# A position-bias stage that evaluates its first layer once per distance and row, and stores its rows skewed

## The chip, the cores and the metric

The kernel runs on one core of a Trainium2 chip. The metric is the device time of one execution in microseconds; the time before is the median of three executions. Engines are named as in the profile: PE is TensorE's matmul, PEld its weight load, DVE is VectorE, ACT is ScalarE, POOL is GpSimd, SP is SyncE (here it only issues DMAs, and issues all of them).

## What is computed

Attention with a learned bias on the scores, then a dense MLP and a soft mixture of experts. Only the bias concerns this case:

```python
pos = np.arange(S)                                   # S = 576, 8 heads, 32 hidden units
rel = (pos[:, None] - pos[None, :]).astype(np.float32)
psi_rel = np.log1p(np.abs(rel))
psi_i = np.log1p(np.maximum(pos[:, None].astype(np.float32), 1.0))
x = (psi_rel / psi_i)[..., None]
h = np.maximum(x @ w1 + b1, 0.0)                     # first layer, 32 units
bias = h @ w2                                        # second layer, 8 heads
scores = scores + bias.transpose(2, 0, 1)[None]      # the same for all 4 batches
```

The kernel takes the factor 1/psi_i out of the ReLU: a row i needs relu(u(d) + b1 psi_i) for the distances d = |i - j|, where u(d) = w1 log1p(d) does not depend on the row.

## The kernel before

**Stages.** The bias stage (class BiasStage) makes the bias of all 576 x 576 positions for 8 heads and writes it to the DRAM tensor bias_rows (10.6 MB). The attention stage follows: 16 units (a pair of heads and a batch) of 9 tiles of scores, each with its bias loaded back from bias_rows into ak.bias, pair by pair of heads. Then come the MLP and the experts. The first loads for attention and the MLP (qk_raw, v, w_in) are issued while the bias stage runs or right behind it.

**The bias stage** has 36 steps (STEPS_A) of 16 rows (ROWS_A). A step s holds 4 hidden tiles c of 128 partitions; partition group g of 32 in tile c holds the 32 hidden units of row 16s + 4c + g. Each tile is 576 columns wide, one for each position j. Its input is a window of the table u, which is laid out as a two-sided ramp of distances, 1152 columns wide and shifted by one column from group to group, so that window(s, c) (L423) begins at the column that fits the rows. The table arrives in two DMAs and is multiplied by w1 in two parts (L541).

Per step: DVE makes tile 0 (relu, L547), ACT tiles 1 and 3 (L535), POOL tile 2 (floor_log, L477). PE multiplies each tile by w2s, 128 x 32 weights, into its own strip of 32 partitions of a PSUM tile res of 128 partitions (16 rows x 8 heads) x 576 columns, in two halves of 288 columns for two PSUM banks (heads, L495 to L511): 8 calls. The trace shows each f32 call as 2 matmuls and 2 weight loads; the four strips run beside each other, so a step is 4 rounds of 4 matmuls (two rounds for each half). DVE then moves res out of PSUM with a scale and an offset (move, L554), and SP stores the 288 KB to bias_rows (L446).

**What sets the order.** DVE's program is relu(s+2), move(s), for each s. The rings are 3 tiles of hidden values for DVE, 6 for ACT (three steps), 4 for POOL, 3 PSUM tiles, and 6 output tiles (OUT_RING), of which the last two lie in the attention buffer pt. A hidden tile is reused once PE's step is done (res_made), an output tile once its store has landed (stored). POOL also splits the queries and keys of attention's first unit between its steps: split_q_high after step 8, split_k_high after 14, split_k_low after 20 (L353), split_q_low after 26 (L363), and all four for the second unit right behind step 35. SP loads the finished bias tiles back behind the stores of steps 12, 20 and 28 and at the end (load_bias_pair, L312 to L324), v at steps 16 and 24, and the second qk_raw at step 20.

Of the kernel before, what the change touches and what calls it, by code (L numbers as in the profile page):

```python
# [19 lines left out]
F32 = mybir.dt.float32  # L20
# [6 lines left out]
P = 128  # L27
# [14 lines left out]
OUT_RING = 6  # L42
VECTOR_RING, SCALAR_RING, POOL_RING = 3, 6, 4
LATE_STEPS = 2

WINDOW_END = SEQ - GROUPS
TABLE_COLS = 2 * SEQ
TABLE_CUT = 512
# [263 lines left out]
def load_bias_pair(sp, ak, bias_flat, hp, t):  # L312

    rows = bias_flat.rearrange("h (i c) -> h i c", c=SEQ)
# [61 lines left out]
class BiasStage:  # L376
# [8 lines left out]
    def __init__(self, nc, ctx):  # L385
        sem = lambda name: ctx.enter_context(nc.semaphore(name))
        self.params_in = sem("params_in")
        self.table_in = [sem(f"table_in{k}") for k in range(2)]
# [8 lines left out]
    def place(self, nc, memory):  # L397
        sb = lambda name, shape: memory.enter_context(nc.sbuf_tensor(name, shape, F32))
        self.table = sb("log_table", [P, TABLE_COLS])
        self.u = sb("log_by_unit", [P, TABLE_COLS])  # L400
        self.vector_hid = [sb(f"vector_hid{k}", [P, SEQ]) for k in range(VECTOR_RING)]
        self.scalar_hid = [sb(f"scalar_hid{k}", [P, SEQ]) for k in range(SCALAR_RING)]
        self.pool_hid = [sb(f"pool_hid{k}", [P, SEQ]) for k in range(POOL_RING)]
# [5 lines left out]
        sb("to_attention", [P, 198])  # L409
# [8 lines left out]
    def place_out(self, nc, memory, attention):  # L418
        late = attention.pt[1][:].rearrange("p x k c -> p (x k c)")
        self.out_sb = [memory.enter_context(nc.sbuf_tensor(f"out_sb{k}", [P, SEQ], F32))[:] for k in range(OUT_RING - 2)]  # L420
        self.out_sb += [late[:, SEQ * k:SEQ * (k + 1)] for k in range(2)]

    def window(self, s, c):  # L423

        first = WINDOW_END - ROWS_A * s - GROUPS * c
        return self.u[:, first:first + SEQ]
# [3 lines left out]

    def tables_wait(self, eng, s, c):

        if WINDOW_END - ROWS_A * s - GROUPS * c < TABLE_CUT:
            eng.wait_ge(self.u_made, 2)
# [6 lines left out]
    def sync(self, sp, d, keep, ak):  # L441
        def store(s):

            sp.wait_ge(self.moved, s + 1)
            rows = d.bias.rearrange("h (i c) -> i h c", c=SEQ)
            sp.dma_start(rows[ROWS_A * s:ROWS_A * (s + 1)], self.out_sb[s % OUT_RING]  # L446
                         ).then_inc(self.stored[s % OUT_RING], 16)

        sp.dma_start(self.params[:], d.small).then_inc(self.params_in, 16)
        for k, cols in enumerate((slice(TABLE_CUT, TABLE_COLS), slice(0, TABLE_CUT))):  # L450
            sp.dma_start(self.table[:, cols], d.table[:, cols]).then_inc(self.table_in[k], 16)
# [20 lines left out]
    def gpsimd(self, pool, ak):  # L472
        def floor_log(s):
            self.tables_wait(pool, s, 2)
            if s >= POOL_RING:
                pool.wait_ge(self.res_made, s - POOL_RING + 1)
            pool.tensor_scalar(self.pool_hid[s % POOL_RING][:], self.window(s, 2), LARGEST,  # L477
# [17 lines left out]
    def tensor(self, pe):  # L495
        def heads(s):
# [27 lines left out]
    def scalar(self, act):  # L524
# [4 lines left out]
        for s in range(STEPS_A):  # L529
            for c in (1, 3):  # L530
                n = 2 * s + c // 2
                self.tables_wait(act, s, c)
                if n >= SCALAR_RING:
                    act.wait_ge(self.res_made, (n - SCALAR_RING) // 2 + 1)
                act.activation(self.scalar_hid[n % SCALAR_RING][:], self.window(s, c), ACT.Relu,  # L535
                               bias=self.shift[:, self.row_col(s, c)]).then_inc(self.hid_by_scalar, 1)

    def vector(self, dve):
        def make_u(k, cols):
            dve.wait_ge(self.table_in[k], 16)  # L540
            dve.tensor_scalar(self.u[:, cols], self.table[:, cols], self.w1_col, None, ALU.mult).then_inc(self.u_made, 1)  # L541

        def relu(s):
            self.tables_wait(dve, s, 0)
# [18 lines left out]
        make_u(0, slice(TABLE_CUT, TABLE_COLS))  # L563
# [1199 lines left out]
```

## Time and profile before

| | us |
|---|---|
| median of three executions | 814.58 (814.2 to 816.38) |
| the profiled execution | 814.53 |
| its span in the profile | 812.8 |
| first hidden tile starts / last move of the bias stage ends | 5.24 / 61.4 |

The profile is one execution. Its span runs from the first to the last instruction; 1.7 us lie outside it. A row of the timeline gives start, duration, engine, line, operation and how many instructions are merged in it; the windows give the busy time of each engine in a stretch, the granted clock of TensorE, the mean busy share of the 16 DMA engines, and what they moved. A duration runs from an instruction's start to its end, and neighbours on one engine overlap by some tens of ns, so that the distance of two starts is the cost of one in a row of them. Most of the span (about 750 us) belongs to later stages, where the change does nothing of its own.

### The profile page before, as it was taken

The page shows a single profiled execution, that of the slowest core. Times are in us where ns is not written, and L with a number is a line of the kernel's source. Part 1 is how long each engine was busy: PE and PEld are TensorE (multiplying, and loading weights), DVE is VectorE, ACT ScalarE, POOL GpSimd, SP SyncE. Part 2 cuts the span into 40 slices and gives each one's busy share as a digit, 9 for nine tenths or more (in the row PEclk, how much of TensorE's full clock was granted, in tenths as well). Part 3 has the DMA queues.
Part 4 walks back from the last instruction along what each step waited for, and adds up shares of the span by engine and source line. Part 5 has one row for each costly group of instructions (what it writes and reads, how often), then busy time and mean ns, then how long its engine had stood idle before and what let it go on. Part 6 is the DMA issues. An engine that isn't in the chain of part 4 may idle for free. (4 is left out here: it accounts for less than half of the span.)

```text
span 812.8 us, 13708 instructions
## 1 busy us (share of the span) xinstructions
PE 773.9 (95%) x5264; PEld 628.1 (77%) x5264; DVE 465.0 (57%) x957; ACT 315.4 (39%) x654; POOL 176.8 (22%) x112
## 2 busy tenths in 40 slices
PE   6889999999999999999999999999999999998976
PEld 3337878787877777889999999899999999985334
DVE  7997767767676776776533534444454353345133
ACT  7976565656664765433211211211121121123122
POOL 6675445534553350010100100100010000000000
PEclk9999999999999999999999999999999999999985
DMA  6899544236225301520100100010000007783998
GB/s 190 257 322 328 217 165 150 78 136 225 77 106 183 121 25 53 186 49 1 39 1 1 31 11 0 1 40 1 1 0 1 1 1 258 257 297 122 335 349 273
DMA packets 52480, 99.26 MB, mean 122 GB/s; under 512 B 6208, under 2 KB 22336, under 8 KB 50368
## 3 DMA queue, kind: packets, MB, share of 16 engines
q1 hardware_dynamic: 52416, 98.39, 36.5%
q8 instruction: 42, 0.69, 0.4%
q14 instruction: 22, 0.18, 0.1%
HBM read 82.97 MB, written 15.41 MB: 121 GB/s over the span
## 5 line engine op out<-in xcount | busy, mean ns | idle before, releaser
L1023 ACT ACTIVATE g_hi<-g 128x384 fp32r<-128x384 f32 x96 | 50.4, 525 | 303.3 <-DVE g L988 303.3
L984 DVE TENSOR_SCALAR neg<-h,alpha 128x384 f32<-128x384 f32 x96 | 59.3, 617 | 181.6 <-PE h L949 181.4
L855 ACT ACTIVATE prob<-prob,nmax 128x576 f32<-128x576 f32 x128 | 98.7, 771 | 92.7 <-DVE nmax L805 92.6
L949 PE MATMUL h<-x_hi,w_in_hi 128*128 128x384 f32 x384 | 129.7, 338 | 0.0
L805 DVE CUSTOM_DVE_ANT_0 prob<-scores,bias 128x576 f32<-128x576 f32 x128 | 91.6, 752 | 66.7 <-PE scores L731 53.0
L949 PE MATMUL h<-x_hi,w_in_lo 128*128 128x384 f32 x384 | 129.1, 336 | 0.0
L949 PE MATMUL h<-x_lo,w_in_hi 128*128 128x384 f32 x384 | 129.0, 336 | 0.0
L964 PE MATMUL y<-w_out_hi,g_hi 128*128 128x512 f32 x288 | 112.6, 391 | 0.0
L964 PE MATMUL y<-w_out_lo,g_hi 128*128 128x512 f32 x288 | 112.1, 389 | 0.0
L964 PE MATMUL y<-w_out_hi,g_lo 128*128 128x512 f32 x288 | 112.1, 389 | 0.0
L731 PE MATMUL scores<-k_hi,q_st 128*128 128x288 f32 x336 | 96.5, 311 | 2.3 <-DVE nmax L805 2.3
L731 PE MATMUL scores<-k_lo,q_st 128*128 128x288 f32 x336 | 88.8, 293 | 0.0
L224 POOL TENSOR_TENSOR x_raw<-xx,x_raw 128x1536 f32<-128x1536 f32 x6 | 21.0, 3508 | 281.1 <-DVE x_lo L235 228.9
L743 PE MATMUL turn_bank<-consts,prob 128*128 128x128 f32 x512 | 72.8, 275 | 4.8 <-DVE pt L657 4.5
L731 PEld LDWEIGHTS scores<-k_hi,q_st 128*128 128x128 f32 x336 | 63.2, 188 | 17.2 <-issue 13.3
L949 PEld LDWEIGHTS h<-x_hi,w_in_hi 128*128 128x128 f32 x384 | 72.2, 188 | 4.1 <-issue 0.9
L949 PEld LDWEIGHTS h<-x_lo,w_in_hi 128*128 128x128 f32 x384 | 72.2, 188 | 3.2
L949 PEld LDWEIGHTS h<-x_hi,w_in_lo 128*128 128x128 f32 x384 | 72.2, 188 | 0.0
L770 PE MATMUL sums<-pt,v 128*64 128x320 f32 (+1 forms) x512 | 69.1, 412 | 1.1 <-DVE fifth L827 1.1
L743 PEld LDWEIGHTS turn_bank<-consts,prob 128*128 128x128 f32 x512 | 58.0, 141 | 12.3 <-ACT prob L855 9.9
L731 PEld LDWEIGHTS scores<-k_lo,q_st 128*128 128x128 f32 x336 | 63.4, 189 | 0.0
L964 PEld LDWEIGHTS y<-w_out_hi,g_lo 128*128 128x128 f32 x288 | 54.1, 188 | 11.6
(157 smaller groups left out, 1246.5 us busy)
## 6 DMA issues: line engine op xcount, KB each, us to landing
expert_weights<-moe_w_dram SPq DMA_DIRECT2D x22, 1024.0 KB, 7.7
qk_raw<-qk_dram SPq DMA_DIRECT2D x16, 1184.0 KB, 5.9
expert_weights<-moe_w_dram SPq DMA_DIRECT2D x16, 512.0 KB, 9.0
bias_rows<-out_sb SPq DMA_DIRECT2D x24, 288.0 KB, 4.1
v<-v_dram SPq DMA_DIRECT2D x16, 320.0 KB, 3.0
bias<-bias_rows SPq DMA_DIRECT2D x16, 288.0 KB, 3.2
x_raw<-inverses SPq DMA_DIRECT2D x12, 384.0 KB, 5.0
out_dram<-xx SPq DMA_DIRECT2D x18, 256.0 KB, 3.2
```

The costliest lines, as they stand in the source:

```text
L224: pool.tensor_tensor(keep.x_raw[0][:], keep.chunk(m), keep.x_raw[1][:], ALU.mult).then_inc(keep.x_scaled, 1)
L731: last = pe.matmul(self.scores[n % 2][:, half, place], ak.q_st[j][:, first:first + P], part[:, x, cols], start=i == 0, stop=i == len(parts ...
L743: last = pe.transpose(self.turn_bank[n % 2][:, kt, :], prob[:, first + P * kt:first + P * kt + P], keep.ident)
L770: last = pe.matmul(self.sums[TAIL * x:TAIL * (x + 1), 0:count], v[:, block, :], moving, start=kt == 0, stop=kt == K_TILES)
L805: dve.tensor_tensor_reduce(out=self.prob_of(s).rearrange("p (a b) -> p a b", a=2), in0=self.scores[n % 2][:, :, 0:HALF], in1=ak.bias[:, s] ...
L855: act.activation(self.prob_of(s), self.prob_of(s), ACT.Exp, bias=self.nmax[:, k:k + 1], scale=-1.0, accum_out=keep.total[:, u % 2, col:col ...
L949: last = pe.matmul(self.h[n % 3][:, 0:MLP_CHUNK], weights.in_tile(part, f, kt), x[:, kt, :], start=kt == 0 and x is keep.x_hi and part is ...
L964: last = pe.matmul(self.y[t][:], part[n % 3][:, P * t:P * t + P], weights.out_tile(w, f), start=f == 0 and part is self.g_hi and w is weig ...
L984: dve.tensor_scalar(self.neg[n % 2][:], bank, 0.0, keep.alpha[:, f:f + 1], ALU.min, ALU.mult).then_inc(self.neg_made, 1)
L1023: act.activation(self.g_hi[n % 3][:], self.g[n % 2][:], ACT.Copy).then_inc(self.g_hi_made, 1)
```

## The change

The table becomes one-sided: u(d) for d = 0 to 576, the same in all groups, 577 columns, in one DMA and one multiplication. A step's hidden tiles hold relu(u(d) + b1 psi_i) for the distances d = 0 to reach(s) - 1 only, where reach(s) = max(c + 1, 592 - c) and c = 16s + 15 is the step's centre: 577 columns at step 0, 305 at step 17, 304 at step 18, 576 at step 35. PE reads the same tile twice: backward (a step of -1) for the result columns up to the centre, forward behind it. The result is 592 columns wide (SPAN), for all 16 rows with the same centre, and each row's 576 wanted columns lie at another place in it. The place is set right by the store: bias_rows has a pitch of 608 elements for a row (ROW_PITCH), and row i of a step is written from element 1 + i of its row on, so that the wanted columns of each row begin at element 16; load_bias_pair reads from there. The halves are 296 columns, and the half that holds the centre is done in two runs: 12 calls in a step in place of 8. The output ring has 7 tiles in place of 6, each 592 wide; two of them are placed with the stage's own buffers.

```diff
-OUT_RING = 6
+OUT_RING = 7
-WINDOW_END = SEQ - GROUPS
-TABLE_COLS = 2 * SEQ
-TABLE_CUT = 512
+SPAN = SEQ + ROWS_A
+ROW_PITCH = SEQ + 2 * ROWS_A
+TABLE_COLS = SEQ + 1
...
-    rows = bias_flat.rearrange("h (i c) -> h i c", c=SEQ)
+    rows = bias_flat[:, 0:SEQ * ROW_PITCH].rearrange("h (i c) -> h i c", c=ROW_PITCH)[:, :, ROWS_A:ROWS_A + SEQ]
...
-    def window(self, s, c):
-
-        first = WINDOW_END - ROWS_A * s - GROUPS * c
-        return self.u[:, first:first + SEQ]
+    def centre(self, s):
+
+        return ROWS_A * s + ROWS_A - 1
+
+    def reach(self, s):
+
+        return max(self.centre(s) + 1, SPAN - self.centre(s))
+
+    def runs(self, s, half):
+
+        first, last = SPAN // 2 * half, SPAN // 2 * (half + 1)
+        turn = min(max(self.centre(s) + 1, first), last)
+        return [(cols, falling) for cols, falling in ((slice(first, turn), True), (slice(turn, last), False))
+                if cols.stop > cols.start]
+
+    def distances(self, hid, s, cols, falling):
+
+        c = self.centre(s)
+        if falling:
+            return hid[:, c + 1 - cols.stop:c + 1 - cols.start][:, ::-1]
+        return hid[:, cols.start - c:cols.stop - c]
...
-            rows = d.bias.rearrange("h (i c) -> i h c", c=SEQ)
-            sp.dma_start(rows[ROWS_A * s:ROWS_A * (s + 1)], self.out_sb[s % OUT_RING]
+            first, pitch = ROW_PITCH * ROWS_A * s + 1, ROW_PITCH + 1
+            rows = d.bias[:, first:first + ROWS_A * pitch].rearrange("h (i c) -> i h c", c=pitch)
+            sp.dma_start(rows[:, :, 0:SPAN], self.out_sb[s % OUT_RING]
...
-            pool.tensor_scalar(self.pool_hid[s % POOL_RING][:], self.window(s, 2), LARGEST,
+            pool.tensor_scalar(self.pool_hid[s % POOL_RING][:, 0:self.reach(s)], self.u[:, 0:self.reach(s)], LARGEST,
...
-                for c in range(GROUPS):
-                    last = pe.matmul(self.res[s % 3][HIDDEN * c:HIDDEN * (c + 1), half, 0:HALF], self.w2s,
-                                     hid[c][:, HALF * half:HALF * (half + 1)], start=True, stop=True)
+                for cols, falling in self.runs(s, half):
+                    at = slice(cols.start - SPAN // 2 * half, cols.stop - SPAN // 2 * half)
+                    for c in range(GROUPS):
+                        last = pe.matmul(self.res[s % 3][HIDDEN * c:HIDDEN * (c + 1), half, at], self.w2s,
+                                         self.distances(hid[c], s, cols, falling), start=True, stop=True)
...
-                act.activation(self.scalar_hid[n % SCALAR_RING][:], self.window(s, c), ACT.Relu,
+                act.activation(self.scalar_hid[n % SCALAR_RING][:, 0:self.reach(s)], self.u[:, 0:self.reach(s)], ACT.Relu,
...
-            dve.tensor_scalar(self.vector_hid[s % VECTOR_RING][:], self.window(s, 0), self.shift[:, self.row_col(s, 0)],
+            n = self.reach(s)
+            dve.tensor_scalar(self.vector_hid[s % VECTOR_RING][:, 0:n], self.u[:, 0:n], self.shift[:, self.row_col(s, 0)],
...
-                              self.res[s % 3][:, :, 0:HALF], self.row_scales[:, s:s + 1], self.rest[:], ALU.mult,
+                              self.res[s % 3][:, :, 0:SPAN // 2], self.row_scales[:, s:s + 1], self.rest[:], ALU.mult,
...
-        make_u(0, slice(TABLE_CUT, TABLE_COLS))
+        dve.wait_ge(self.table_in, 16)
+        dve.tensor_scalar(self.u[:], self.table[:], self.w1_col, None, ALU.mult).then_inc(self.u_made, 1)
...
-        make_u(1, slice(0, TABLE_CUT))
```

## Rows read from the trace of the kernel before

**Rows 1.** Groups by line, first 110 us: busy us, mean ns, idle before and its releasers.
```profile
L535 ACT ACTIVATE scalar_hid<-log_by_unit,shift 128x576 f32<-128x576 f32 x72 | 49.0, 762 | 7.6 <-PE res L509 4.5 <-DVE log_by_unit L541 3.0
...
L547 DVE TENSOR_SCALAR vector_hid<-log_by_unit,shift 128x576 f32<-128x576 f32 x36 | 26.6, 742 | 0.1
```
**Rows 2.** Timeline of ACT from 4 to 62 us: start, duration, merged count.
```profile
12.75 22.77 ACT L535 ACTIVATE scalar_hid<-log_by_unit,shift 128x576 f32<-128x576 f32 x34 [0.34 <-PE res L509]
```
**Rows 3.** Timeline of PE, 15 to 20 us: the first matmul of two steps.
```profile
15.78 0.40 PE L509 MATMUL res<-vector_hid,params 128*32 128x288 f32 x1 [0.15 <-issue]
...
17.11 0.40 PE L509 MATMUL res<-vector_hid,params 128*32 128x288 f32 x1 [0.15 <-issue]
```
**Rows 4.** Timeline of DVE from 12 to 62 us.
```profile
12.69 0.88 DVE L554 TENSOR_SCALAR out_sb<-res,params,rest 128x576 f32<-128x576 f32 x1 [0.48 <-PE res L509]
...
14.70 0.51 DVE L547 TENSOR_SCALAR vector_hid<-log_by_unit,shift 128x576 f32<-128x576 f32 x1
15.13 0.87 DVE L554 TENSOR_SCALAR pt<-res,params,rest 128x576 f32<-128x576 f32 x1
...
18.59 0.93 DVE L547 TENSOR_SCALAR vector_hid<-log_by_unit,shift 128x576 f32<-128x576 f32 x1
...
31.61 0.86 DVE L554 TENSOR_SCALAR pt<-res,params,rest 128x576 f32<-128x576 f32 x1
32.40 2.11 DVE L547 TENSOR_SCALAR vector_hid<-log_by_unit,shift 128x576 f32<-128x576 f32 x1
...
42.13 3.06 DVE L547 TENSOR_SCALAR vector_hid<-log_by_unit,shift 128x576 f32<-128x576 f32 x1
...
50.83 0.88 DVE L554 TENSOR_SCALAR out_sb<-res,params,rest 128x576 f32<-128x576 f32 x1 [0.35 <-DMA bias_rows<-out_sb]
...
52.05 0.87 DVE L554 TENSOR_SCALAR pt<-res,params,rest 128x576 f32<-128x576 f32 x1
...
58.47 0.61 DVE L547 TENSOR_SCALAR vector_hid<-log_by_unit,shift 128x576 f32<-128x576 f32 x1
...
59.78 1.65 DVE L554 TENSOR_SCALAR pt<-res,params,rest 128x576 f32<-128x576 f32 x2
```
**Rows 5.** Timeline of POOL from 4 to 62 us.
```profile
17.66 3.18 POOL L477 TENSOR_SCALAR pool_hid<-log_by_unit,floor 128x576 f32<-128x576 f32 x4
...
31.34 2.85 POOL L353 TENSOR_TENSOR k_lo<-qk_raw,k_hi 128x1152 fp32r<-128x1152 f32 x1
...
42.12 2.76 POOL L363 TENSOR_TENSOR q_st<-q_st,qk_raw 64x1216 fp32r<-64x1216 f32 x1
...
58.85 2.73 POOL L353 TENSOR_TENSOR k_lo<-qk_raw,k_hi 128x1152 fp32r<-128x1152 f32 x1
```
**Rows 6.** Timeline of PE behind the wait at 33 us: one matmul of some rounds.
```profile
36.70 0.69 PE L509 MATMUL res<-vector_hid,params 128*32 128x288 f32 x1
37.18 0.69 PE L509 MATMUL res<-vector_hid,params 128*32 128x288 f32 x1
...
39.87 0.41 PE L509 MATMUL res<-vector_hid,params 128*32 128x288 f32 x1
40.11 0.41 PE L509 MATMUL res<-vector_hid,params 128*32 128x288 f32 x1
```
**Rows 7.** Groups by line and shape, other sizes: busy us, mean ns.
```profile
L230 ACT ACTIVATE x_hi<-x_raw 128x1536 fp32r<-128x1536 f32 x6 | 8.9, 1475 | 0.0
L192 ACT ACTIVATE w_in_hi<-w_in_raw 128x1024 fp32r<-128x1024 f32 x8 | 8.4, 1047 | 0.0
```
**Rows 8.** The same view of DVE: the smallest tensor_scalar of its kind.
```profile
L561 DVE TENSOR_SCALAR shift<-params 128x144 f32<-128x144 f32 x1 | 0.3, 295 | 1.9 <-DMA params<-small_dram 1.9
```
**Rows 9.** Timeline of PE, 722 to 740 us: 128-column matmuls on four strips.
```profile
730.17 1.08 PE L1202 MATMUL bank<-x_raw,phi_tiles 128*32 128x128 f32 x32
```
**Rows 10.** Windows of 2 us: engines' busy us, PE clock, DMA share, GB/s.
```profile
24.00:26.00 2.00, 1.85 (x32) 0.81 (x24) 2.00 (x4) 2.00 (x4) 1.91 (x3) 1.00 0.77 235
...
46.00:48.00 2.00, 1.54 (x20) 0.59 (x16) 2.00 (x4) 1.41 (x2) 1.29 (x2) 0.62 1.05 398
```

More of the change, by code:

```diff
@@ L41 @@
 STEPS_A_TILE = P // ROWS_A
-OUT_RING = 6
+OUT_RING = 7
 VECTOR_RING, SCALAR_RING, POOL_RING = 3, 6, 4
 LATE_STEPS = 2
-WINDOW_END = SEQ - GROUPS
-TABLE_COLS = 2 * SEQ
-TABLE_CUT = 512
+TO_ATTENTION = 46
+SPAN = SEQ + ROWS_A
+ROW_PITCH = SEQ + 2 * ROWS_A
+TABLE_COLS = SEQ + 1
 ROW_COLS = SEQ // GROUPS
@@ L387, in __init__ @@
         self.params_in = sem("params_in")
-        self.table_in = [sem(f"table_in{k}") for k in range(2)]
+        self.table_in = sem("table_in")
         self.u_made, self.shift_made = sem("u_made"), sem("shift_made")
@@ L398, in place @@
         sb = lambda name, shape: memory.enter_context(nc.sbuf_tensor(name, shape, F32))
+        self.out_sb = [sb(f"out_sb{k}", [P, SPAN])[:] for k in range(2)]
         self.table = sb("log_table", [P, TABLE_COLS])
         self.u = sb("log_by_unit", [P, TABLE_COLS])
-        self.vector_hid = [sb(f"vector_hid{k}", [P, SEQ]) for k in range(VECTOR_RING)]
-        self.scalar_hid = [sb(f"scalar_hid{k}", [P, SEQ]) for k in range(SCALAR_RING)]
-        self.pool_hid = [sb(f"pool_hid{k}", [P, SEQ]) for k in range(POOL_RING)]
+        self.vector_hid = [sb(f"vector_hid{k}", [P, TABLE_COLS]) for k in range(VECTOR_RING)]
+        self.scalar_hid = [sb(f"scalar_hid{k}", [P, TABLE_COLS]) for k in range(SCALAR_RING)]
+        self.pool_hid = [sb(f"pool_hid{k}", [P, TABLE_COLS]) for k in range(POOL_RING)]
         self.params = sb("params", [P, GROUPS * HEADS + 2 + ROW_COLS + STEPS_A])
@@ L408, in place @@
         self.one = sb("one", [P, 1])
-        sb("to_attention", [P, 198])
+        sb("to_attention", [P, TO_ATTENTION])
         at = GROUPS * HEADS
@@ L419, in place_out @@
         late = attention.pt[1][:].rearrange("p x k c -> p (x k c)")
-        self.out_sb = [memory.enter_context(nc.sbuf_tensor(f"out_sb{k}", [P, SEQ], F32))[:] for k in range(OUT_RING - 2)]
-        self.out_sb += [late[:, SEQ * k:SEQ * (k + 1)] for k in range(2)]
-    def window(self, s, c):
-        first = WINDOW_END - ROWS_A * s - GROUPS * c
-        return self.u[:, first:first + SEQ]
+        self.out_sb += [memory.enter_context(nc.sbuf_tensor(f"out_sb{k}", [P, SPAN], F32))[:] for k in range(2, OUT_RING - 2)]
+        self.out_sb += [late[:, SPAN * k:SPAN * (k + 1)] for k in range(2)]
+    def centre(self, s):
[12 more added lines that the diff above has]
+        return hid[:, cols.start - c:cols.stop - c]
     def row_col(self, s, c):
         return slice(GROUPS * s + c, GROUPS * s + c + 1)
-    def tables_wait(self, eng, s, c):
-        if WINDOW_END - ROWS_A * s - GROUPS * c < TABLE_CUT:
-            eng.wait_ge(self.u_made, 2)
     def stored_wait(self, eng, steps):
@@ L444, in store @@
             sp.wait_ge(self.moved, s + 1)
-            rows = d.bias.rearrange("h (i c) -> i h c", c=SEQ)
-            sp.dma_start(rows[ROWS_A * s:ROWS_A * (s + 1)], self.out_sb[s % OUT_RING]
+            first, pitch = ROW_PITCH * ROWS_A * s + 1, ROW_PITCH + 1
+            rows = d.bias[:, first:first + ROWS_A * pitch].rearrange("h (i c) -> i h c", c=pitch)
+            sp.dma_start(rows[:, :, 0:SPAN], self.out_sb[s % OUT_RING]
                          ).then_inc(self.stored[s % OUT_RING], 16)
         sp.dma_start(self.params[:], d.small).then_inc(self.params_in, 16)
-        for k, cols in enumerate((slice(TABLE_CUT, TABLE_COLS), slice(0, TABLE_CUT))):
-            sp.dma_start(self.table[:, cols], d.table[:, cols]).then_inc(self.table_in[k], 16)
+        sp.dma_start(self.table[:], d.table).then_inc(self.table_in, 16)
         sp.dma_start(ak.qk_raw[0][:], d.qk[0]).then_inc(ak.qk_in[0], 16)
@@ L1570, in log_table @@
 def log_table():
-    group = np.arange(P)[:, None] // HIDDEN
-    distance = np.abs(np.arange(TABLE_COLS)[None, :] - WINDOW_END - group).astype(np.float32)
-    return np.log1p(distance).astype(np.float32)
+    return np.tile(np.log1p(np.arange(TABLE_COLS).astype(np.float32)), (P, 1))
 def small_params(w1, b1, w2):
@@ L1645, in program @@
 def program(nc, table, small, qk, v, w_in, w_out, alpha, phi, w1, w2, consts, out):
-    bias_rows = nc.dram_tensor("bias_rows", [HEADS, SEQ * SEQ], F32).ap()
+    bias_rows = nc.dram_tensor("bias_rows", [HEADS, SEQ * ROW_PITCH + ROWS_A + 1], F32).ap()
     inverses = nc.dram_tensor("inverses", [HEADS, TOKENS], F32).ap()
```

6 lines of the change are left out of this document (removed).

## Prediction

> **What bounds the kernel now.** After the bias stage the kernel is matmuls almost without a gap, so a microsecond gained in this stage moves everything behind it by one. I read the stage's timeline engine by engine, and looked for the one that never waits. The groups by line show two: ACT's tiles, whose idle time is 7.6 us in all (3.0 of it at the start), and DVE's, with 0.1 us before its ReLUs [rows 1]. ACT runs 34 activations in one piece, 22.77 us [rows 2]: less the last one's 0.76, 33 distances of 0.667 us, so 1.334 us for a step's two tiles. PE starts a step each 1.33 us, and waits before it [rows 3]. So up to 35 us ACT sets the pace.
>
> DVE is just behind. A ReLU costs 0.43 us from its start to the move's, and a move 0.78 to the next ReLU, 1.21 together [rows 4]. But some ReLUs are long: 0.93 at 18.59 in place of 0.51, beside POOL's four tiles in a row from 17.66 (0.8 us each: one ends at 19.2, and the ReLU 0.33 later). At 32.40 and 42.13 a ReLU takes 2.11 and 3.06 us, and ends 0.3 us behind POOL's two-input operations of 31.34 and 42.12 [rows 4, 5]. So a ReLU waits while POOL works, a move doesn't. With these waits DVE needs 18.92 us from the move at 12.69 (step 2) to that at 31.61 (step 16), 1.351 a step: 1.21 and 1.9 us of waits in all, hardly more than ACT's 1.334.
>
> Behind the two long waits PE stood still for about 2 us, and its clock then falls: the window of 46 to 48 has 0.62 granted on average, which is time at the lower of the two levels [rows 10]. A round is then 0.48 us, and 0.24 at the upper level [rows 6]. A step has four rounds: 1.92 us or 0.965. In these stretches PE is the late one.
>
> From 12.69 on I therefore have three stretches: 12.69 to 31.61 (14 steps, ACT and DVE), 31.61 to 52.05 (12 steps, the two long waits and PE's low clock), and 52.05 to the end of the last move at 61.4 [rows 4].
>
> **The change, part by part.**
>
> *Narrower hidden tiles.* The mean reach is (577 + 561 + ... + 305 + 304 + 320 + ... + 576)/36 = 15858/36 = 440.5 columns in place of 576. On ACT the slope is (1475 - 1047)/(1536 - 1024) = 0.836 ns a column [rows 7], so the stage's 72 tiles cost 72 x 135.5 x 0.836 = 8.2 us less, and a step 1.334 - 0.00167 x (576 - reach): 1.20 at step 5, 0.88 at step 17. ACT is off the path from step 5 on. On DVE the slope is (505 - 295)/(576 - 144) = 0.49 ns [rows 4, 8], 66 ns off the mean ReLU, 2.4 us in all. POOL's tiles shrink too, which matters through DVE's waits alone.
>
> *Wider result.* A move handles 592 columns: at most 16/576 of its 0.78 us, so 20 ns more, 0.7 us in all.
>
> *Stretch 1.* DVE leads once ACT is out of the way. Its ReLUs here are those of steps 5 to 18, reach 394 on average: 0.089 us less each, and 0.02 more for the move, so 1.21 - 0.07 = 1.14 us a step, 16.0 us. The waits for POOL (1.9 us) can't grow by much, since POOL's tiles are shorter; without any excess they would be 0.9 (the bursts behind the two splits stay). I take 1.2. Sum 17.2 against 18.9: -1.7 (bounds -2.0 and -1.0).
>
> *More, smaller rounds on PE.* The columns cost 16/576 more: a step at the upper clock 0.99 us. The half with the centre is two runs, so two rounds more. The nearest row of a short round is the group of 128 columns on four strips: 32 matmuls in 1.08 us, less 0.27 for the last one's length, 26 ns each, 0.105 us a round of four [rows 9]; that is as fast as its columns can be, so a shorter round costs between nothing beyond its columns and those 0.105 us. A run is under 128 columns in most steps. Bounds 0.99 and 1.19 us a step, I take 1.08: under DVE's 1.14, not by much. By the Trainium skill (TensorE: Matmul & The Clock Gate, "Wait — 56ns, not 53.3ns?") matmuls start at least about 25 ns apart however small, four in 0.1 us, as in this row. The same section has about 62 ns for a matmul where its instructions are decoded by the sequencer's program; by it 24 matmuls would need 1.49 us a step, and the row of 26 ns speaks against it here.
>
> *Start.* The table's DMA is 32 KB shorter and the multiplication 63 columns: -0.1 us. The second table DMA, its SP slot and the second multiplication (0.96 us of DVE) go too, but DVE then waits 0.48 us for PE's third step anyway [rows 4]; nothing. Steps 0 to 2 run at the low clock: three times 0.05 us for the columns, and six short rounds at between nothing and 0.15 us. Together +0.4 (bounds 0 and +1.0).
>
> *Stretch 2.* The long waits stay. Each lies between the operation's length less one period of DVE (1.6 us) and its whole length (2.8): they were 1.6 and 2.6, so the sum may come out 1 us to either side. DVE's own work is 0.065 us a step less (reach 408 on average), -0.8 in 12 steps. But in some five of them PE at its low clock is the late one, and PE's step is 0.1 us longer: +0.4. And at 50.83 the move waited 0.35 us for its store [rows 4]: DMA is full from 30 us on (share 1.05 at 46 to 48, [rows 10]). The ring's seventh tile gives 1.2 us, the faster steps and wider stores take about as much: +0.2 (bounds -0.35 and +1). Stretch 2: -0.2 (bounds -2 and +2).
>
> *Stretch 3.* The tiles are nearly as wide as before (512 to 576). Five ReLUs at 0.03 less, eight moves at 0.02 more: 0.
>
> *Stores.* In 24 to 26 us only stores are in flight: 235 GB/s at a share of 0.77, so 305 GB/s, 0.97 us of all engines for 295 KB [rows 10]. With 592 columns 0.99. Their rows now start at any multiple of 4 bytes. No row of the trace has such a start; it can't be quicker, and from above I have only that a store costs less than the step's own time before DMA decides. I take nothing, and price the other case below. By the Trainium skill (DMA: Bandwidth & Descriptors, "How a descriptor splits into AXI transactions") a transfer is cut at addresses that are multiples of 256 bytes: the rows of before are nine whole pieces, the new ones ten or eleven in part filled, some 82 beats in place of 72. By that estimate a store costs 1.11 us, 4 us of DMA time in the stage.
>
> *Loads back and what follows.* The bias tiles are the same bytes from rows at a pitch; attention's first tiles wait for no load before or after (the last bias tile is wanted 9 us behind the last move, and comes some 8 us behind it). Nothing.
>
> **Sum.** -1.7 + 0.4 - 0.2 + 0 = -1.5 us. Against the profiled execution's 814.5 us, which is also the median, that is **813.0 us**.
>
> **Rivals.**
>
> *A: DVE's waits melt.* POOL's shorter tiles fit into the move's shadow (0.78 us), and both long waits come at their short end; PE, busy more evenly, keeps its clock. DVE's own chain from 12.9 on is 34 moves at 0.80 and 31 ReLUs at 0.35, 38 us, with 3.3 for the long waits and 1 of the rest: the last move ends at 55.5 in place of 61.4. It speaks against it that the clock fell behind each long wait. It would give 809.
>
> *B: nothing comes of it.* Behind step 35 POOL runs its two-input operation at 58.85, only 0.38 us after DVE's last ReLU began at 58.47 [rows 4, 5]. If POOL gets there first, this ReLU waits up to 2.7 us, and the gain is gone: 815.
>
> *C: unaligned stores (slower).* The windows of 2 us from 10 to 62 us, of which two stand in [rows 10], have shares that add up to 45 of 52 us: 6.8 us of DMA time are free, 4.3 once the stage is 1.5 us shorter and its rows wider. An extra D us for each store costs 36 D, of which these 4.3 and the seventh tile's 1.2 are covered. It decides from D = 0.15 on, a store of 1.14 us, close to the page's estimate. At D = 0.3 it is 10.8 - 5.5 = 5.3 us behind the forecast: 818.
>
> *D: PE reads backward at half its rate (slower).* No row shows a backward read. Half of all columns are falling: a step would cost 1.08 + 0.99 x (s + 1)/37, over 1.334 from step 9 on, 2.0 at the end. Steps 9 to 35 sum to 46 us against 36 before (27 at 1.334), +10: 824. The point is 1.4 times the cost per column.
>
> **Chances.** Forecast (sum within its bounds, 810.5 to 814.8): 0.50, A 0.17, B 0.13, C 0.13, D 0.07. A measurement of this kernel tells 0.3% (2.4 us) from no change, so faster is below 812.1 and slower above 817.0. Of the forecast's 0.50 I give 0.17 to faster and the rest to same; with A that is 0.34 faster; same 0.33 + 0.13 + 0.03 of C = 0.49; slower 0.10 + 0.07 = 0.17. The range takes A's nearer part and C to its price: 809.0 to 818.0.
>
> **What would show each step.** ACT's two tiles of step 17 at 0.88 us and long idle times on ACT; DVE's ReLU down to 0.37 us at steps 17 and 18 and the distance of moves near 1.14 us in stretch 1, which ends near 30.3 us; PE's step near 1.0 to 1.1 us at the upper clock, the same at steps with many falling columns as at others (else D); a store's landing near the 4 us of before and waits of a move for DMA under 1 us (else C); the two long ReLUs, the low clock behind them, and the last ReLU either side of POOL's operation (B). The prediction is wrong at its root if the stage ends more than 4 us from 60 us.

## The result and the profile after

| | before | after |
|---|---|---|
| median of six executions each, us | 814.15 (810.84 to 816.38) | 809.17 (806.76 to 809.93) |
| the profiled execution, its span, us | 814.53, 812.8 | 806.76, 805.0 |
| first ReLU starts / last move ends, us | 5.25 / 61.43 | 4.77 / 56.38 |
| first matmul of the MLP, us | 322.0 | 316.7 |

The ratio is 0.9936 [0.9911, 0.9962]: 0.64% faster, 5.0 us. Both kernels were run again beside the experiments: there the changed one has 0.9973 [0.9954, 0.9992] (810.70 against 813.07), 2.4 us. The two intervals overlap only from 0.9954 to 0.9962, so I read the gain as lying between 2.4 and 5.0 us. The first profiled execution of after is the fastest of its six, and both profiled executions of before lie 1.4 us above the thirty-execution medians of that kernel; that is why one pair of traces shows more than the medians do.

Where the time went is read best at four marks in DVE's timeline: the start of the moves of steps 2, 16 and 28, and the end of the last one. Each cell is the mean of two traces of the kernel, with both in brackets:

| stretch | before | after | difference | predicted |
|---|---|---|---|---|
| up to move 2 | 12.52 (12.69, 12.34) | 11.42 (11.18, 11.65) | -1.1 | +0.4 |
| 1: moves 2 to 16 | 18.93 (18.92, 18.94) | 16.73 (16.73, 16.72) | -2.2 | -1.7 |
| 2: moves 16 to 28 | 20.33 (20.44, 20.21) | 19.22 (18.96, 19.47) | -1.1 | -0.2 |
| 3: to the end of the last | 9.41 (9.38, 9.43) | 9.37 (9.51, 9.23) | 0.0 | 0 |

Together -4.4 us, where -1.5 was forecast. Not all of it belongs to the change: the first stretch scatters, as the further traces below show. From the end of the last move to the MLP's first matmul it is 260.6 and 260.4 us in the two traces before, 260.3 and 261.2 in the two after. In the second trace of after a tile of attention waits for its bias to be loaded back:

```profile
64.51 0.76 DVE L815 CUSTOM_DVE_ANT_0 prob<-scores,bias 128x576 f32<-128x576 f32 x1 [1.21 <-DMA bias<-bias_rows]
```

Neither trace of before has such a wait, so about a microsecond can be lost there.

The groups by line of after, first 110 us, answer to [rows 1] (busy us, mean ns, idle before and its releasers):

```profile
L549 ACT ACTIVATE scalar_hid<-log_by_unit,shift 128x577 f32<-128x577 f32 (+35 forms) x72 | 42.1, 654 | 8.3 <-PE res L524 4.9 <-DVE log_by_unit L574 2.5
L564 DVE TENSOR_SCALAR out_sb<-res,params,rest 128x592 f32<-128x592 f32 x26 | 23.0, 883 | 3.1 <-PE res L524 1.5 <-DMA bias_rows<-out_sb 1.4
L557 DVE TENSOR_SCALAR vector_hid<-log_by_unit,shift 128x577 f32<-128x577 f32 (+35 forms) x36 | 21.7, 604 | 0.1
```

ACT lost 6.9 us of work and DVE's ReLUs 4.9, and a wait of 1.4 us for a store stands before DVE's moves. DVE's timeline answers to [rows 4]:

```profile
11.18 0.89 DVE L564 TENSOR_SCALAR out_sb<-res,params,rest 128x592 f32<-128x592 f32 x1
...
26.54 0.36 DVE L557 TENSOR_SCALAR vector_hid<-log_by_unit,shift 128x305 f32<-128x305 f32 x1
26.82 0.88 DVE L564 TENSOR_SCALAR out_sb<-res,params,rest 128x592 f32<-128x592 f32 x1
...
27.91 0.88 DVE L564 TENSOR_SCALAR out_sb<-res,params,rest 128x592 f32<-128x592 f32 x1
28.72 1.95 DVE L557 TENSOR_SCALAR vector_hid<-log_by_unit,shift 128x320 f32<-128x320 f32 x1
...
36.06 0.42 DVE L557 TENSOR_SCALAR vector_hid<-log_by_unit,shift 128x400 f32<-128x400 f32 x1
...
37.20 2.14 DVE L557 TENSOR_SCALAR vector_hid<-log_by_unit,shift 128x416 f32<-128x416 f32 x1
...
46.87 0.89 DVE L564 TENSOR_SCALAR out_sb<-res,params,rest 128x592 f32<-128x592 f32 x1 [1.39 <-DMA bias_rows<-out_sb]
...
53.17 0.60 DVE L557 TENSOR_SCALAR vector_hid<-log_by_unit,shift 128x576 f32<-128x576 f32 x1
...
55.49 0.89 DVE L564 TENSOR_SCALAR out_sb<-res,params,rest 128x592 f32<-128x592 f32 x1
```

Two moves now start 1.09 us apart (26.82 to 27.91), a ReLU of 305 columns takes 0.36 us, and the long ReLUs take 1.95 and 2.14 us where before had 2.11 and 3.06. POOL's timeline of after answers to [rows 5]:

```profile
27.77 2.72 POOL L354 TENSOR_TENSOR k_lo<-qk_raw,k_hi 128x1152 fp32r<-128x1152 f32 x1
...
36.34 2.77 POOL L364 TENSOR_TENSOR q_st<-q_st,qk_raw 64x1216 fp32r<-64x1216 f32 x1
...
53.54 2.74 POOL L354 TENSOR_TENSOR k_lo<-qk_raw,k_hi 128x1152 fp32r<-128x1152 f32 x1
```

The operation at 36.34 comes 0.28 us *behind* the start of a ReLU (36.06), so that this one passes, a move follows it, and the next ReLU waits for what is left of the 2.77 us. Before, it began 0.01 us *ahead* of a ReLU (42.12 and 42.13), which waited all of it. The windows of after (columns as in [rows 10]):

```profile
30.00:40.00 10.00, 7.76 (x156) 4.65 (x160) 10.00 (x14) 7.28 (x13) 7.60 (x10) 1.00 1.00 310
40.00:50.00 10.00, 8.01 (x168) 5.17 (x164) 8.61 (x15) 7.71 (x13) 4.68 (x8) 1.00 1.01 372
46.00:48.00 2.00, 1.40 (x39) 0.97 (x28) 1.13 (x2) 1.55 (x3) 1.20 (x2) 1.00 1.04 394
```

The granted clock of PE is 1.00 in all three windows, where [rows 10] has 0.62 for the last one; DVE is the one that isn't busy, 8.61 of 10 us, and the DMA engines are full.

### The profile page after: what moved, and what is told of

It reads as the page before. It is cut to its first block and busy times, and to the rows that moved or that the text cites. A ratio compares the mean times of both kernels' runs of the same rounds, so it can differ in the third digit from the quotient of the medians.

```text
span 805.0 us, 14156 instructions
## 1 busy us (share of the span) xinstructions
PE 769.7 (96%) x5552; PEld 631.5 (78%) x5552; DVE 459.6 (57%) x956; ACT 308.4 (38%) x654; POOL 171.0 (21%) x112
```

## The experiments

Twelve kernels ran in three groups, each group on one chip with the kernel before run beside it (27 to 30 executions). Ratios are to that. The theory that they were written for: ACT had set the pace, with the change DVE and then DMA set it, and the rest was where a wait fell by chance. The last part held; of the first, experiments 2 and 5 show that ACT shared its place with DVE.

**1. Both kernels again, no edit.**

> The changed kernel once more, beside the others of this group, as the value that they are compared with, and as a second trace. In the first trace TensorE's clock rose 2.7 us after its first matmul (5.4 us in the kernel before) and did not fall behind the two long waits of DVE's ReLUs. Theory 1 (PE, with 6 rounds a step and shorter pauses, keeps its clock): the clock stays up behind both waits again, last move ends near 56 us. Theory 2 (chance: where the pauses fall differs from run to run): at least one of the two falls of the clock comes back, the last move ends 1 to 2 us later. Time 806 to 811 us.

> The kernel before, as a second trace and as a measure of the scatter (ratio 1 by construction). Theory 1 (the low clock behind the two long waits belongs to the kernel before): both falls of the clock are there again and the last move ends near 61 us. Theory 2 (chance): at most one fall, the last move ends near 59.5 us, and the changed kernel's true gain is 2 to 3 us rather than 5.

Measured: after 810.70 us, 0.9973 [0.9954, 0.9992]; before 812.06, 0.9988 [0.9974, 1.0002]. These are the second traces of the table above. Stretch 1 repeats to 0.02 us in both kernels and the two long ReLUs too (before 2.11 and 3.08, after 1.97 and 2.15). The start and stretch 2 do not: they scatter by up to 0.5 us each, the start with the moment at which PE becomes fast (below), stretch 2 with where the store waits fall. DVE's timeline of after, second trace:

```profile
45.71 0.89 DVE L564 TENSOR_SCALAR pt<-res,params,rest 128x592 f32<-128x592 f32 x1 [0.99 <-DMA bias_rows<-pt]
...
47.84 0.89 DVE L564 TENSOR_SCALAR out_sb<-res,params,rest 128x592 f32<-128x592 f32 x1 [0.85 <-DMA bias_rows<-out_sb]
```

Two waits, 1.84 us, in place of one of 1.39. The windows of before, second trace:

```profile
46.00:48.00 2.00, 1.54 (x16) 0.68 (x16) 2.00 (x4) 1.45 (x2) 0.98 (x2) 0.54 1.07 395
48.00:50.00 2.00, 2.00 (x24) 1.00 (x20) 2.00 (x4) 1.11 (x2) 0.74 (x1) 0.61 1.00 345
```

The fall of the clock behind the long wait is there in both traces of before and in neither of after. It isn't foreign to the changed kernel, though: experiment 4 has a version with it.

**2. The full width again, on all engines and on ACT alone.** First kernel, against the changed one:

```diff
-  act.activation(...[:, 0:self.reach(s)], self.u[:, 0:self.reach(s)], ...)
+  act.activation(...[:, 0:TABLE_COLS], self.u[:, 0:TABLE_COLS], ...)
-  n = self.reach(s)                     # DVE's ReLU, and POOL's tile likewise
+  n = TABLE_COLS
```

> The changed kernel, but all hidden tiles 577 columns wide (more than the products read), everything else as changed. Theory 'narrower tiles': ACT needs 1.334 us a step again, the stage loses nearly all of its 5 us, 813 to 815 us. Theory 'PE's clock and the earlier start': these stay, the stage keeps about 2.5 us of gain, 811 to 812 us.

Measured: 813.13 us, 0.9997 [0.9984, 1.001]. The whole gain in time is gone. Stretch 1 is back at 18.91 us and no move waits for a store. But the stage ends at 59.12, so of its 4.4 us the widths account for some 2.4, and 2.1 stay, near what the second theory had for the stage: among them a start 0.3 us earlier and long ReLUs of 2.10 and 2.22 us, 0.9 less together than in before. The second kernel has the ACT line alone.

> The changed kernel, but ACT's two tiles of a step 577 columns wide, those of DVE and POOL narrow. Theory 'ACT set the pace before': 36 steps of 1.334 us keep the stage from ending before 4.8 + 48 + 1.5 = 54.5 us, and with its pauses for the rings near 58 to 59 us: 811 to 813 us, most of the loss of the all-wide kernel. Theory 'DVE with its waits for POOL sets the pace': under 1 us slower than the changed kernel.

Measured: 810.94 us, 0.9974 [0.9959, 0.9988]; no change against the changed kernel's 0.9973. Its ACT timeline:

```profile
4.81 37.67 ACT L549 ACTIVATE scalar_hid<-log_by_unit,shift 128x577 f32<-128x577 f32 x56 [2.59 <-DVE log_by_unit L574]
```

and in DVE's:

```profile
48.31 0.89 DVE L564 TENSOR_SCALAR out_sb<-res,params,rest 128x592 f32<-128x592 f32 x1 [0.71 <-DMA bias_rows<-out_sb]
```

ACT works 56 tiles without a gap: stretch 1 takes 18.49 us in place of 16.73. So ACT's 1.334 us a step is enough to hold stretch 1. About half of it is made up by move 28 (48.31, against 46.87 and 47.84 in after): stretch 2 takes 18.29 us, since DVE still has its short ReLUs and its wait for a store is 0.71 us in place of 1.4 and 1.8. The stage ends at 57.46, 0.4 and 1.1 us later than in after, and not at the 58 to 59 of the first theory.

That doesn't make ACT the one bound of before. Its tiles for step 16 end at 28.85 (the 24th of the row from 12.75 in [rows 2]: 23 distances of 0.667 us, and 0.76), DVE's at 29.15, and PE begins the step behind that:

```profile
28.55 0.60 DVE L547 TENSOR_SCALAR vector_hid<-log_by_unit,shift 128x576 f32<-128x576 f32 x1
```

Worked out so for each step of stretch 1, the last tile in before is ACT's up to step 9 and DVE's from step 10 on, by 0.1 to 0.4 us; with all tiles wide it is DVE's from step 6 on. So in before the two engines share the bound, and the change gains because it relieves both. That DVE's full width alone would hold the stretch too is likely by these rows, but not shown: such a kernel wasn't run.

**3. The clock without the rest.** The kernel before with PE kept busier: after the first half of each step, four matmuls on 96 of its columns are repeated.

```diff
+  if half == 0:
+      for c in range(GROUPS):
+          pe.matmul(self.res[s % 3][HIDDEN*c:HIDDEN*(c+1), 0, 0:96], self.w2s, hid[c][:, 0:96], start=True, stop=True)
```

> The kernel before, with one more call of 96 columns for each of the four strips in each step (repeated work, result the same): a step of PE is 1.13 us in place of 0.965, under ACT's 1.334. Theory 1 (a busier PE keeps its clock): the clock doesn't fall behind the long waits and rises earlier at the start, and the kernel becomes 1 to 3 us FASTER with more work, 811 to 813 us. Theory 2 (the clock is chance or set by the long pauses alone): 814 to 816 us, the same falls of the clock as before.

Measured: 814.68 us, 1.0013 [1.0002, 1.0024]. Its windows:

```profile
46.00:48.00 2.00, 1.87 (x43) 0.81 (x36) 2.00 (x4) 1.80 (x3) 0.75 (x2) 1.00 1.05 400
48.00:50.00 2.00, 2.00 (x44) 1.23 (x48) 2.00 (x4) 2.00 (x4) 1.26 (x2) 1.00 1.04 398
```

The clock stays up behind the long waits, and there nothing comes of it: stretch 2 takes 20.51 us against 20.33. In before, DVE's only wait for PE at the low clock is 0.34 us, and it is the long ReLUs that cost. This kernel's second long ReLU is short (2.25 us), its first long (2.81): the phase moved, the sum (5.06 against 5.17) hardly. Something does come of it at the start. PE's first fast round comes 3.3 us behind its first matmul, and not 5.7 as in before, and ACT never waits for PE there:

```profile
4.95 29.72 ACT L539 ACTIVATE scalar_hid<-log_by_unit,shift 128x576 f32<-128x576 f32 x44 [2.73 <-DVE log_by_unit L545]
```

Move 2 begins 0.8 us earlier (11.72), stretch 1 takes 0.7 less (18.21), and the stage ends at 59.59, 1.6 us earlier than in before. The time doesn't show it: this trace has the longest rest of all (last paragraph of this section).

**4. Stores.** First the skew: rows at a pitch of 640 elements, each row of a step written from the same column (the skew is left out, so this bias isn't the right one; all sizes are kept).

```diff
-ROW_PITCH = SEQ + 2 * ROWS_A
+ROW_PITCH = 640
-  first, pitch = ROW_PITCH * ROWS_A * s + 1, ROW_PITCH + 1
+  first, pitch = ROW_PITCH * ROWS_A * s, ROW_PITCH
```

> The changed kernel with every bias row stored from the start of its row at a pitch of 640 elements, so that all stores start at multiples of 256 bytes; the skew is left out, so the bias isn't the right one. Theory 'unaligned rows cost DMA time' (the page's estimate, 1.11 us a store in place of 0.99): the move's wait for a store (1.4 and 1.3 us in the two traces) is gone, last move 1.3 us earlier, 809 to 810 us beside 810.7. Theory 'they cost nothing': the wait and the landing time (4.7 us median) stay within 0.3 us.

Measured: 809.82 us, 0.9962 [0.9947, 0.9976]. The times from issue to landing of the bias rows' DMAs, first of the changed kernel:

```profile
DMA to landing us min/median/max: 2.6/3.8/8.6
```

and of this one:

```profile
DMA to landing us min/median/max: 2.7/3.7/8.4
```

The same; before has 2.7/3.6/9.2. Two moves still wait, 0.85 and 1.30 us, so the waits aren't gone. The stage ends at 59.76, but this says nothing of the stores: move 2 comes 1.1 us later (12.47), and in step 34 PE pauses for 1.1 us with nothing that the trace names ahead of it.

The run doesn't test the alignment that its expectation speaks of. The heads lie 17 elements more than a multiple of 64 apart in bias_rows, so that with this pitch only the first head's rows start at multiples of 256 bytes. It shows no cost of the skew as such. For the alignment there is a better pair, before, where every row starts at such a multiple (pitch 2304 bytes, heads without a gap), and after. The DMA queue's packets from 10 to 22 us, where the stores are most of the traffic, are first those of before, then of after (packets, MB, share of 16 engines):

```profile
q1 hardware_dynamic: 1847, 2.48, 75.3%
q1 hardware_dynamic: 2027, 2.92, 84.7%
```

That is 274 KB for each microsecond of all engines in before and 287 in after, and a single row's packet takes 93 ns (median, 2304 bytes) and 95 (2368 bytes), as its length would have it. By the Trainium skill (DMA: Bandwidth & Descriptors, "How a descriptor splits into AXI transactions") I had estimated 1.11 us for a store in place of 0.99. That took the worst start of a row for all rows; over all rows of after the rule gives 78.3 beats in place of 72, an estimate of 1.06 us. The packets show neither, so here the measurement decides against that estimate. Second, the ring as it was:

```diff
-OUT_RING = 7
+OUT_RING = 6
```

> The changed kernel with 6 output tiles in place of 7. The changed kernel's moves wait 1.3 to 1.4 us for a store once, where DMA is full. With one tile less the wait should come one step earlier and be longer by one step, 1.15 us: last move about 1 us later, 811 to 812 us. If DMA isn't the bound there: no difference.

Measured: 812.18 us, 0.9987 [0.9972, 1.0001]. DVE's timeline:

```profile
45.58 0.89 DVE L564 TENSOR_SCALAR out_sb<-res,params,rest 128x592 f32<-128x592 f32 x1 [1.02 <-DMA bias_rows<-out_sb]
...
47.90 0.89 DVE L564 TENSOR_SCALAR out_sb<-res,params,rest 128x592 f32<-128x592 f32 x1 [0.94 <-DMA bias_rows<-out_sb]
```

The waits are about as long as with seven tiles (1.96 us together, against 1.39 and 1.84), but at moves 26 and 27 in place of 27 and 28. The stage ends at 58.39, 1.3 and 2.0 us later than in after, but 0.9 and 1.3 of this are there at move 16 already (29.25), before the ring matters. Stretch 2 takes 20.05 us, 0.6 and 1.1 more than in after, and that is what these traces show for the seventh tile; the times don't tell it. Here the changed kernel has the low clock too, behind the two waits (granted 0.75 from 48 to 50 us, and then):

```profile
50.00:52.00 2.00, 2.00 (x32) 1.24 (x28) 2.00 (x5) 0.27 (x1) 0.20 (x1) 0.50 0.93 282
```

DVE is busy for all of both windows, so it doesn't wait for PE there.

**5. The long waits, and the DMA wait, taken away.** POOL's two low splits are cut into four pieces each, one behind each of four steps:

```diff
-  if s == 20: split_k_low(pool, ak, 0)
-  if s == 26: ... split_q_low(pool, ak, 0)
+  if s in range(18, 22): split_k_low_piece(pool, ak, s - 18)    # 288 columns each
+  if s in range(24, 28): ... split_q_low_piece(pool, ak, s - 24)  # 304 columns each
```

> The changed kernel with POOL's two long operations (k_low, q_low of the first unit) in four pieces each, one behind each of steps 18 to 21 and 24 to 27, so that no ReLU of DVE waits more than 0.75 us for POOL. Theory 'DVE's waits set the stage': the two long ReLUs (1.95 and 2.14 us) fall under 0.9, last move 2.5 to 3.3 us earlier, 807.5 to 808.5 us. Theory 'DMA is the next bound' (its share is 0.98 to 1.0 from 30 us on): the wait of a move for its store grows by as much as the ReLUs lose, last move at most 1 us earlier, 810 to 811 us.

Measured: 809.59 us, 0.9962 [0.9947, 0.9977]. The ReLUs beside the pieces take 0.54 to 0.94 us in place of 1.95 and 2.14, and moves 16 to 26 take 13.81 us against 15.08. But move 28 is at 47.37, not earlier than in after: DVE arrives sooner and waits 1.06 and 0.94 us for stores, the second of them here:

```profile
47.37 0.90 DVE L585 TENSOR_SCALAR out_sb<-res,params,rest 128x592 f32<-128x592 f32 x1 [0.94 <-DMA bias_rows<-out_sb]
```

The stage ends at 56.53. So the next version moves the loads that compete with the stores between 30 and 50 us, the second qk_raw and both v, to the start, with the long operations whole again:

```diff
+  sp.dma_start(ak.qk_raw[1][:], d.qk[1]).then_inc(ak.qk_in[1], 16)      # behind qk_raw[0]
+  for k in range(2):
+      sp.dma_start(ak.v[k][:], d.v[k]).then_inc(ak.v_in[k], 16)
...
-  if s in (16, 24): ...                                                  # v
-  if s == 20: ...                                                        # qk_raw[1]
```

> The changed kernel with the second qk_raw and both v issued at the start, right behind the first qk_raw, in place of behind steps 16, 20 and 24: 1.8 MB, 4.7 us of all DMA engines by 390 GB/s, moved from the stretch where DMA is full (from 28 us on) to the one before 12 us, where it stands nearly idle. Theory 'DMA holds the changed kernel in the second half': the moves' waits for a store (1.4 us in one trace, 1.8 in the other) are gone, last move 1.4 to 1.8 us earlier (near 55 us), 808.5 to 809.5 us. Theory 'the waits are a side effect of DVE running ahead for a moment': they go, but the last move stays near 56.5 us.

Measured: 809.15 us, 0.9958 [0.9942, 0.9973]. Its windows:

```profile
30.00:40.00 10.00, 7.21 (x144) 4.24 (x144) 10.00 (x14) 7.67 (x14) 7.62 (x9) 1.00 0.89 264
40.00:50.00 10.00, 9.63 (x196) 6.28 (x197) 10.00 (x18) 8.47 (x14) 6.43 (x10) 1.00 0.91 268
```

The share falls from 1.00 and 1.01 to 0.89 and 0.91, no move waits for a store, DVE is busy for all 10 us of both windows, and move 28 comes at 46.10. The last move ends at 55.80, between the two theories; the first long ReLU was the longer one this time (2.46 us). Both edits together:

> As the kernel with early loads, and with POOL's two long operations in four pieces each. In pieces alone the stretch of steps 16 to 26 was 1.3 us shorter and DMA's waits took most of it back. Theory 'DMA was the reason': with the loads out of the way both gains stand, last move near 53.5 us, 806.5 to 808 us. Rival 'PE or the end of the stage takes over': not below 55 us.

Measured: 806.48 us, 0.9926 [0.9899, 0.9952]. Now both stand: stretch 2 takes 16.09 us, against 19.22 in after, and the last move ends at 54.42. That is the fastest version, ahead of both kernels. The same two edits on the kernel before:

> The kernel before with the same two edits. Theory 'ACT's 1.334 us a step bound the kernel before': its 72 wide tiles need 48 us from 4.9 on whatever DMA and POOL do, so the last move can't end before 54.5, and with the waits of the start ends near 57 us: 810 to 811.5 us, and the gap to the changed kernel with the same edits is 3 us or more in the stage. Rival 'the change's gain came from fewer waits only': the gap shrinks under 1 us.

Measured: 811.96 us, 0.9995 [0.9981, 1.0008], the end at 58.76. With the long waits and the store waits out of both, the change is worth 5.5 us (811.96 to 806.48), and 4.3 in the stage. The gap that the first theory named is there, but its reason isn't: ACT alone would need 18.7 us for the 14 steps of stretch 1, which takes 19.77. From step 10 on DVE's tile is the last, at step 26 by 2.4 us; after step 16 this is because its ReLUs, at full width, wait longer for the pieces:

```profile
29.09 0.98 DVE L567 TENSOR_SCALAR vector_hid<-log_by_unit,shift 128x576 f32<-128x576 f32 x1
...
41.45 1.12 DVE L567 TENSOR_SCALAR vector_hid<-log_by_unit,shift 128x576 f32<-128x576 f32 x1
```

So this pair shows what narrower tiles on all engines are worth, and not ACT's share.

Last, with a longer ring:

```diff
-OUT_RING = 7
+OUT_RING = 9
```

> The changed kernel with early loads, pieces, and 9 output tiles (four of them in the attention buffer). If a wait for a store is left with seven tiles it goes, up to 1 us earlier; if none is left, no difference. The last bias tile for attention still needs all stores, so a backlog at the end shows as a wait of DVE's ninth tile there.

Measured: 808.76 us, 0.9951 [0.9934, 0.9968]. No store wait, but there was none with seven. The two intervals overlap, so the difference from seven tiles isn't told. DVE's timeline shows what is late next, attention's tile for its bias:

```profile
63.33 0.76 DVE L835 CUSTOM_DVE_ANT_0 prob<-scores,bias 128x576 f32<-128x576 f32 x1 [1.92 <-DMA bias<-bias_rows]
```

It is 0.96 us in the version with seven.

**What scatters, and what stays open.** The ten traces with the one-sided table reach move 2 at 11.18 to 12.84 us, 11.95 on average; the three of before and of its version with early loads at 11.92 to 12.69, 12.32 on average. It goes with PE: its rounds of some 290 columns come 0.48 us apart at first and 0.25 later, and the first fast one comes 2.9 to 6.4 us behind the first matmul in the ten, 4.7 to 5.7 in the three. This is read from the rounds alone; the granted clock of those windows is 1.00. What decides the moment stays open. The eight of the ten with narrow tiles on all engines take 16.7 to 17.3 us for stretch 1, 17.0 on average; in the four slowest of them the ReLU of step 7 takes 1.42 us. So the change itself is worth about 0.4 us at the start and 1.9 in stretch 1, and the two traces of after show about 1 us more than that by luck.

From the MLP's first matmul to the end of an execution it takes 489.7 to 494.9 us, without order by kernel (before 492.5 and 493.1, after 490.1 and 493.4). So a difference of 1 to 2 us between two of these versions isn't told by their times. The full width on all engines and the kernel before with more matmuls are the plainest cases: their stages end 2.1 and 1.6 us before that of the kernel before, and their times are no lower.

## Why the prediction was wrong

The forecast was 813.0 us, 1.5 us less than before, under the 2.4 us that can be told from no change. The time came out at 809.17, at the lower edge of the range, which had reached there for the sake of rival A. The step that failed is the sum of the start and stretch 2: +0.4 and -0.2 us were put down, -1.1 and -1.1 measured. The start's sign was wrong, and in stretch 2 the long ReLUs and the clock were put too high, the waits behind POOL's other tiles at nothing, and the waits for a store too low. Stretch 1 had the right mechanism and nearly the right size.

- **What bounded the kernel** held in part. "Up to 35 us ACT sets the pace" is so up to step 9; from step 10 on DVE with its waits for POOL was the later one by 0.1 to 0.4 us (experiment 2). The prediction's own 1.351 us a step for DVE, against 1.334, pointed there.
- **Narrower tiles** held. ACT's tiles take 654 ns on average in place of 762, 7.8 us less in all (forecast 8.2; 6.9 by busy time); DVE's ReLU took 0.36 us at 305 columns (forecast 0.37); the move costs 0.80 from start to start. DVE's period fell to 1.09 to 1.15 us.
- **"I take 1.2"** for the excess in stretch 1 was a little high. Against its neighbours' period the three moves behind 12.37 (1.51, 1.41 and 1.31 us apart) and one later show 0.8 us. POOL's shorter tiles let DVE through. Stretch 1: -2.2 in the two traces, just outside the bounds given, and -1.9 over all eight traces with narrow tiles, inside them.
- **PE's rounds** were over-priced. A step takes 1.01 us (below), not 1.08, so at the upper clock PE stays under DVE's 1.09. Nothing in the sum hung on this value.
- **Start, +0.4**, failed: -1.1. The term counted slower rounds of PE at a low clock that was taken to last as long as before. In the first trace of after the first fast round comes 2.9 us behind the first matmul, in before 5.7. Over ten traces this moment moves by 3.5 us, and -0.4 of the -1.1 is left, so most of the difference is luck of the two traces; a sign couldn't be forecast from it. The first ReLU, forecast 0.1 us earlier, starts at 4.77 and 4.94 us in after and at 5.25 and 4.87 in before; the scatter hides that.
- **Stretch 2, -0.2**, failed in size. From start to start and as means of two traces its parts are: long ReLUs -1.1 (forecast 0 with 1 us to either side); the other ten ReLUs -1.3, of which 0.8 were forecast by their width, and the rest is that the ReLU behind each long one waits less for POOL (0.85 us to the move before, 0.35 and 0.56 after), a term put at nothing; DVE's wait for PE at the low clock -0.3 (forecast +0.4); moves +0.2; store waits +1.4 (forecast +0.2, upper bound +1). They add up to the -1.1 measured. The clock term was wrong in kind: it charged PE's longer step where PE was late, but PE's lateness reached DVE only once, with 0.34 us, and in the kernel that keeps the clock stretch 2 is no shorter. The DMA term was too small although the row was there: the share of 1.05 said that the stage was at DMA's rate, and what DVE gains before such a stretch comes back to it as a wait.
- **Stretch 3**: 0, as forecast.
- **Loads back**, nothing, failed in one of two traces: attention waited 1.21 us for a bias tile (above), and the way from the stage to the MLP was 0.9 us longer.
- **Stores**: the price held (nothing); the estimate beside it was too high by its own rule (experiment 4).

The rivals: **A** named the time (809) and two of its three causes: the ReLUs' waits shrank and the clock stayed. It had no DMA wait, and put the end of the stage at 55.5 (56.38 and 57.07 measured). The kernel with the early loads, which takes that wait away, ends at 55.80, but partly by luck: from move 2 to the end A had 42.6 us, this kernel takes 44.4, and an early move 2 (11.37, not 12.9) makes up for it. A deserved more than 0.17: the falls of the clock in before were held against it, and they turned out to cost hardly anything. **B** was close in both kernels: POOL's operation at 53.54 comes 0.37 us behind the last ReLU (53.17), as before at 0.38. **C** is excluded by the packets in experiment 4: its D of 0.15 us a store would be a sixth more DMA time for the same bytes, and a row of after costs no more for its length than one of before. **D** is excluded by the rows of falling columns below.

## What to carry to other kernels

When engines with little slack behind them are relieved, follow the gain up to the next full resource: here the 2.2 us of stretch 1 arrived in a stretch where DMA was full, and 1.4 us were handed back there as waits for stores, until loads that nobody was waiting for yet were moved to the start of the stage. Before calling one engine the bound, look for each step at which tile ends last: two engines within 2% of each other share the place, and relieving one of them gives little (stretch 1 went from 18.93 to 18.49 us with DVE and POOL relieved and ACT not). A wait whose length depends on which of two engines begins first is to be read as two values with its phase (0.28 us behind, or 0.01 us ahead), in the new timing, and not as an average. A low clock counts for what the bounding engine waits for it, not for the time that PE spends in it: nothing to speak of behind the long waits here, but about 1.5 us before move 16, as experiment 3 shows. And two traces are few where one of the stretches scatters by more than a microsecond.

## What was not expected of the hardware

**A backward read costs nothing.** PE's timeline of after has rounds of 296 columns read backward at step 28, and a step near the start:

```profile
9.22 0.41 PE L524 MATMUL res<-vector_hid,params 128*32 128x296 f32 x1
...
9.47 0.41 PE L524 MATMUL res<-vector_hid,params 128*32 128x296 f32 x1
...
9.72 0.20 PE L524 MATMUL res<-vector_hid,params 128*32 128x48 f32 x1
...
10.73 0.22 PE L524 MATMUL res<-vector_hid,params 128*32 128x64 f32 x1
...
27.48 0.20 PE L524 MATMUL res<-vector_hid,params 128*32 128x8 f32 x2
...
27.55 0.42 PE L524 MATMUL res<-vector_hid,params 128*32 128x296 f32 x1
...
43.17 0.41 PE L524 MATMUL res<-vector_hid,params 128*32 128x296 f32 x1
43.42 0.41 PE L524 MATMUL res<-vector_hid,params 128*32 128x296 f32 x1
```

The two rounds at 43.17 are falling and 0.25 us apart, as forward ones are (9.22 to 9.47). A whole step with its six rounds takes 1.01 us (9.72 to 10.73), hardly more than its columns' 0.99 (296/288 of the 0.965 before).

**Rounds of 8 columns.** Two of them, eight matmuls on four strips, take 0.07 us together (27.48 to 27.55): 9 ns a matmul, where the 128-column row of before had 26 [rows 9]. I had taken 0.105 us a round as the upper end; it is 0.035 here. The Trainium skill (TensorE: Matmul & The Clock Gate, "Wait — 56ns, not 53.3ns?") gives about 25 ns as the least distance of two starts; here, on four strips side by side, the trace goes below it, with 35 ns from one round to the next on each strip.

**POOL's lock on DVE, to 0.2 us.** The long ReLU of after ends at 39.34 (37.20 + 2.14), POOL's operation at 39.11 (36.34 + 2.77); the move at 36.40, whose input is in PSUM, passes meanwhile in its usual 0.88 us. By the Trainium skill (SBUF — State Buffer, "SBUF: two separate sides") GpSimd and a DVE instruction in a 2-port perf mode share a pair of ports that the one which starts first holds for its whole instruction. The trace agrees: the ReLU of 36.06 passes and that of 37.20 waits. The pieces of 0.8 to 0.95 us in experiment 5 show the remedy:

```profile
39.36 0.94 DVE L578 TENSOR_SCALAR vector_hid<-log_by_unit,shift 128x432 f32<-128x432 f32 x1
```

That is the longest ReLU beside them in the changed kernel. At full width, in the kernel before with the same pieces, it is 1.13 us.
